# Linear attention feeding two split-precision MLPs: attention outputs produced feature by token, placed into the MLP's input rows by SBUF-to-SBUF transfers

## The diff under test

The attention output is made feature by token. In the values' share, `V` is now the stationary operand (48 columns for a head) and the masked scores `SM` move (128 columns); in the carried state's share, the decayed state `DC` is stationary and the queries move, one head at a time, so that `DP` and the two ACT copies that filled it are gone. The copy of `Y` to SBUF and the three transposes are gone. The even head of a pair lands on partitions 0 to 47, the odd one on 64 to 111. ACT and DVE split it into a new buffer `XA` (112 partitions x 512 for each part), and six transfers within SBUF for each step put the rows of `XA` into `X`, which holds high and low parts side by side; the rows of the first MLP's input weights are permuted on the host to match. The first MLP's blocks of a tile wait for these transfers (`x_laid`). On TensorE the two state matmuls (L292) now stand with the rest of the new state, without a semaphore between them, and new state and values' share come ahead of the four blocks of an iteration rather than between them; the sync engine loads keys, queries, values and decays in another order, and `V` has two buffers rather than three. The product of `newton_a` goes to the query buffer, and `RT` is gone.

```diff
...
 FB = D_FF // P
 BLOCKS = TILES * FB
 WCH = KT * P + D_MODEL
-VB = 3
+VB = 2
 GB = 4
 COUPLES = 2
 WORK = 4
...
 
         WH = sb("WH", [P, FB, WCH], F32R)
         WL = sb("WL", [P, FB, WCH], F32R)
-        XH = sb("XH", [P, 2, KT, TILE], F32R)
-        XL = sb("XL", [P, 2, KT, TILE], F32R)
+        X = sb("X", [P, 2, KT, 2, TILE], F32R)
+        XH, XL = X[:, :, :, 0, :], X[:, :, :, 1, :]
+        XA = sb("XA", [P, PAIRS, 2, STEP], F32R)
         T = sb("T", [P, COUPLES * WORK * 2 * TILE])
         GH = sb("GH", [P, GB, TILE], F32R)
         GL = sb("GL", [P, GB, TILE], F32R)
...
         LD = sb("LD", [P, 3, TILE])
         DEC = sb("DEC", [P, 2, PAIRS, STEP + 1])
         RS = sb("RS", [P, PAIRS, STEP])
-        RT = sb("RT", [P, PAIRS, STEP])
         QK = sb("QK", [P, 3, PAIRS, STEP])
         KN = sb("KN", [P, PAIRS, 2, DH])
         V = sb("V", [P, VB, D_MODEL])
         DC = sb("DC", [P, PAIRS, DH])
-        DP = sb("DP", [P, PAIRS, 2 * DH])
         SM = sb("SM", [P, 2, PAIRS, STEP])
-        YN = SM[:, 0, 0:KT, :].rearrange("p a n -> p (a n)")
         MASK = sb("MASK", [P, STEP])
         ONES = sb("ONES", [P, STEP])
         IDENT = sb("IDENT", [P, P])
...
         def h_bank(n):
             return bank[3 + n % 2] if n < BLOCKS else bank[4 + n % 4]
 
-        def x_parts(c):
-            b, off = (c // SPT) % 2, (c % SPT) * STEP
-            y = Y[:, 0:KT * STEP].rearrange("p (a n) -> p a n", a=KT)
-            return y, XH[:, b, :, off:off + STEP], XL[:, b, :, off:off + STEP]
+        Y4 = Y.rearrange("p (a n) -> p a n", a=PAIRS)
+
+        def x_place(c):
+
+            b, t = (c // SPT) % 2, slice((c % SPT) * STEP, (c % SPT + 1) * STEP)
+            for i, p in HALVES:
+                yield X[i * DH:(i + 1) * DH, b, :, :, t], XA[p:p + DH, 0:KT, :, :]
+                yield X[2 * DH:P, b, i, :, t], XA[p:p + 32, KT, :, :]
+                yield X[2 * DH + 16 * i:2 * DH + 16 * (i + 1), b, 2, :, t], XA[p + 32:p + DH, KT, :, :]
 
         def g_parts(n):
             return (x[:, n % GB:n % GB + 2, :].rearrange("p a n -> p (a n)") for x in (GH, GL))
...
                         e.wait_ge(S["state_made"], left(c - VB))
                 e.dma_start(V[:, c % VB, :], v[c]).then_inc(s_v[c % VB], 16)
 
+            def lay_x(c):
+                e.wait_ge(S["x_low"], c + 1)
+                for to, of in x_place(c):
+                    e.dma_start(to.bitcast(F32), of.bitcast(F32)).then_inc(S["x_laid"], 16)
+
             def load_w1(f):
                 if f >= RAW1:
                     e.wait_ge(S["w_low1"], f - RAW1 + 1)
...
             load_alpha(2)
             load_w1(1)
             load_w1(2)
-            load_kq(1)
             e.dma_start(CF[:, :], coef.to_broadcast([P, 6])).then_inc(S["coef"], 16)
             load_w1(3)
             load_v(1)
-            load_alpha(3)
-            load_w1(4)
-            load_w1(5)
-            load_kq(2)
-            load_w1(6)
-            load_v(2)
-            load_alpha(4)
-            load_w1(7)
-            load_w1(8)
-            load_kq(3)
-            load_w1(9)
-            load_v(3)
-            load_alpha(5)
-            load_w1(10)
-            load_w1(11)
-            load_kq(4)
-            load_w1(12)
-            load_w1(13)
-            load_v(4)
-            load_alpha(6)
-            load_w1(14)
-            load_w1(15)
-            for c in range(5, STEPS):
-                load_kq(c)
-                load_v(c)
+            for c in range(SPT + 2):
+                load_kq(c + 1)
+                if c:
+                    load_v(c + 1)
+                load_alpha(c + 3)
+                for f in range(4 + 3 * c, min(7 + 3 * c, FB)):
+                    load_w1(f)
+                if c:
+                    lay_x(c - 1)
+            for c in range(SPT + 1, STEPS):
                 if c + 2 < STEPS:
-                    load_alpha(c + 2)
-                if c % SPT == 2 and c >= 14:
-                    i = (c - 14) // SPT
+                    load_kq(c + 2)
+                    load_v(c + 2)
+                if c + 4 < STEPS:
+                    load_alpha(c + 4)
+                lay_x(c)
+                if c % SPT == 0 and c >= 12:
+                    i = (c - 12) // SPT
                     e.wait_ge(S["x2_out"], i + 1)
                     e.dma_start(x2_dram[i], XO[:, :]).then_inc(S["x2"], 16)
             e.wait_ge(S["x2_out"], 4)
...
                                      QK[p:p + DH, c % 2, j, :], start=True, stop=True)
                 m.then_inc(S["scored"], 1)
 
-            def state_half(c, i):
-                p = ODD * i
-                if not (carries(c) and leaves(c)):
-                    return
-                e.wait_ge(S["masked1"], c + 1)
-                if i:
-                    e.wait_ge(S["state0"], left(c) - c // SPB - 1)
-                e.matmul(G1[p:p + DH, 0:PAIRS * DH], IDENT[p:p + DH, p:p + DH],
-                         DC[p:p + DH, :, :].rearrange("p a n -> p (a n)"),
-                         start=True, stop=False).then_inc(S[f"state{i}"], 1)
-
             def new_state(c):
                 if not leaves(c):
                     return
                 e.wait_ge(s_v[c % VB], 16 * (c // VB + 1))
                 e.wait_ge(S["masked1"], c + 1)
                 if carries(c):
-                    e.wait_ge(S["state1"], left(c) - c // SPB - 1)
+                    for i, p in HALVES:
+                        e.matmul(G1[p:p + DH, 0:PAIRS * DH], IDENT[p:p + DH, p:p + DH],
+                                 DC[p:p + DH, :, :].rearrange("p a n -> p (a n)"), start=True, stop=False)
                 for h in range(HEADS):
                     p = ODD * (h % 2)
                     m = e.matmul(G1[p:p + DH, (h // 2) * DH:(h // 2 + 1) * DH], KN[:, h // 2, h % 2, :],
...
             def y_begin(c):
                 if not carries(c):
                     return
-                e.wait_ge(S["d_paired"], 2 * carried(c))
+                e.wait_ge(S["decayed_state"], carried(c))
+                e.wait_ge(S["decayed_q"], c + 1)
                 e.wait_ge(S["x_low"], c)
-                for a in range(PAIRS):
-                    m = e.matmul(Y[:, a * 2 * DH:(a + 1) * 2 * DH], QK[0:ROWS, c % 2, a, :],
-                                 DP[0:ROWS, a, :], start=a == 0, stop=False)
+                for j in range(PAIRS):
+                    for i, p in HALVES:
+                        m = e.matmul(Y4[p:p + DH, j, :], DC[p:p + DH, j, :], QK[p:p + DH, c % 2, j, :],
+                                     start=j == 0, stop=False)
                 m.then_inc(S["y_begun"], 1)
 
             def y_end(c):
...
                     e.wait_ge(S["y_begun"], carried(c))
                 elif c:
                     e.wait_ge(S["x_low"], c)
-                for h in range(HEADS):
-                    m = e.matmul(Y[:, h * DH:(h + 1) * DH], SM[:, h % 2, h // 2, :],
-                                 V[:, c % VB, h * DH:(h + 1) * DH],
-                                 start=not carries(c) and h == 0, stop=h == HEADS - 1)
+                for j in range(PAIRS):
+                    for i, p in HALVES:
+                        m = e.matmul(Y4[p:p + DH, j, :], V[:, c % VB, (2 * j + i) * DH:(2 * j + i + 1) * DH],
+                                     SM[:, i, j, :], start=not carries(c) and j == 0, stop=j == PAIRS - 1)
                 m.then_inc(S["y_made"], 1)
-
-            def transpose_y(c):
-                e.wait_ge(S["y_copied"], c + 1)
-                for j in range(KT):
-                    m = e.transpose(Y[:, j * STEP:(j + 1) * STEP], YN[:, j * P:(j + 1) * P], IDENT[:, :])
-                m.then_inc(S["y_turned"], 1)
 
             def block_in(n):
                 m, i, f = n // BLOCKS, n // FB, n % FB
                 b, h = i % 2, h_bank(n)
                 if m == 0:
                     e.wait_ge(S["w_low1"], f + 1)
-                    e.wait_ge(S["x_low"], (i + 1) * SPT)
+                    e.wait_ge(S["x_laid"], 96 * (i + 1) * SPT)
                     if n >= 2:
                         e.wait_ge(S["h_taken"], n - 1)
                 else:
...
             e.wait_ge(S["ident"], 1)
             e.wait_ge(S["ones"], 1)
             keep_warm(26)
+            for j in range(PAIRS):
+                e.matmul(Y4[:, j, :], IDENT[:, :], ONES[:, :], start=True, stop=True)
             transpose_k(0)
             keep_warm(5)
             scores(0)
+            new_state(0)
             y_end(0)
-            new_state(0)
             transpose_k(1)
             keep_warm(5)
-            for c in range(1, SPT):
-                transpose_y(c - 1)
+            for c in range(1, SPT + 1):
                 scores(c)
                 y_begin(c)
-                state_half(c, 0)
-                state_half(c, 1)
-                y_end(c)
-                new_state(c)
-                transpose_k(c + 1)
-            transpose_y(SPT - 1)
-            scores(SPT)
-            y_begin(SPT)
+                if c < SPT:
```

(102 more changed lines are left out.)

## The program it belongs to

```python
def _attn_ref(q, k, v, alpha):           # batch 4, heads 8, seq 768, head_dim 48
    state = zeros((B, H, D, D))
    for t in range(S):
        state = alpha[:, :, t, :, None] * state + einsum('bhd,bhe->bhde', k[:, :, t], v[:, :, t])
        y[:, :, t] = einsum('bhd,bhde->bhe', q[:, :, t], state)
    return y

def _moe_ref(x, w_in, w_out, a, b):      # 3072 tokens, d_model 384, d_ff 2048
    h = x @ w_in
    P = a[0] + a[1] * h + a[2] * h**2 + a[3] * h**3
    Q = 1.0 + abs(b[0]) * abs(h) + abs(b[1]) * h**2
    return (P / (Q + 1e-06)) @ w_out

def _moe2_ref(x, w_in, w_out):           # same sizes
    h = x @ w_in
    sp = where(h > 20.0, h, log1p(exp(minimum(h, 20.0))))
    return (h * tanh(sp)) @ w_out

# output = _moe2_ref(_moe_ref(attention by token, 384 features))
```

## The kernel as it stood

| What | Value |
|---|---|
| Median of 3 runs | 1014.82 us |
| The profiled execution's own time | 1011.59 us |
| Its span | 1009.7 us |
| TensorE matmul (PE) busy | 972.2 us, 96% |
| VectorE (DVE) busy | 930.6 us, 92% |
| ScalarE (ACT) busy | 714.6 us, 71% |
| GpSimd (POOL) busy | 35.0 us, 3% |
| Mean granted TensorE clock | 0.975 of full speed |
| DMA | 46.52 MB, mean 46 GB/s |

### One profiled run, no edit

The page is one execution under the profiler, slowest core; times in us unless marked ns, Lnnn a source line. Parts: engine busy times, 40 slices in busy tenths (PEclk is TensorE's granted clock), DMA queues, the critical chain, the costliest instruction groups (busy, mean ns, idle before and its releaser), DMA issues. The chain is left out here.

```text
span 1009.7 us, 14215 instructions
## 1 busy us (share of the span) xinstructions
PE 972.2 (96%) x5296; PEld 825.9 (82%) x5296; DVE 930.6 (92%) x979; ACT 714.6 (71%) x980; POOL 35.0 (3%) x29
## 2 busy tenths in 40 slices
PE   6898999999999999999999897999999999999997
PEld 6676878788787888777877676999999999999996
DVE  5989999899999999989899998999999999999995
ACT  3569888888888898888899974555565555555553
POOL 4540000000000000000000000000000000000000
PEclk8779999999999999999999998999999999999999
DMA  6641111121111211210004231001010010000000
GB/s 172 178 128 40 33 32 32 32 55 55 48 32 32 64 32 49 70 47 11 32 1 141 79 94 63 1 1 63 1 63 1 1 63 1 2 31 1 32 1 31
DMA packets 19315, 46.52 MB, mean 46 GB/s; under 512 B 2864, under 2 KB 9008, under 8 KB 19248
## 3 DMA queue, kind: packets, MB, share of 16 engines
q1 hardware_dynamic: 19248, 45.63, 15.6%
HBM read 36.18 MB, written 9.44 MB: 45 GB/s over the span
## 5 line engine op out<-in xcount | busy, mean ns | idle before, releaser
L358 PE MATMUL PS<-XH,WH 128*128 128x512 f32 x576 | 233.9, 406 | 6.9 <-ACT T L511 6.3
L360 PE MATMUL PS<-XH,WL 128*128 128x512 f32 x576 | 228.3, 396 | 0.0
L359 PE MATMUL PS<-XL,WH 128*128 128x512 f32 x576 | 227.7, 395 | 0.0
L535 ACT ACTIVATE GH<-T 128x1024 fp32r<-128x1024 f32 x96 | 102.3, 1066 | 89.6 <-DVE T L792 89.2
L385 PE MATMUL PS<-WH,GH 128*128 128x384 f32 x384 | 130.3, 339 | 7.6 <-issue 6.1
L358 PEld LDWEIGHTS PS<-XH,WH 128*128 128x128 f32 x576 | 109.2, 190 | 32.9 <-issue 12.9
L387 PE MATMUL PS<-WH,GL 128*128 128x384 f32 x384 | 130.2, 339 | 0.0
L386 PE MATMUL PS<-WL,GH 128*128 128x384 f32 x384 | 129.7, 338 | 0.0
L360 PEld LDWEIGHTS PS<-XH,WL 128*128 128x128 f32 x576 | 108.7, 189 | 24.2
L526 ACT ACTIVATE T<-T,CA 128x1024 f32<-128x1024 f32 x96 | 110.7, 1153 | 21.9 <-issue 10.7
L359 PEld LDWEIGHTS PS<-XL,WH 128*128 128x128 f32 x576 | 109.1, 189 | 18.5
(11 more groups left out here) (68 smaller groups left out, 1538.0 us busy)
## 6 DMA issues: line engine op xcount, KB each, us to landing
LD<-akq SPq DMA_DIRECT2D x48, 192.0 KB, 3.5
T<-w SPq DMA_DIRECT2D x16, 384.0 KB, 5.6
LD<-w SPq DMA_DIRECT2D x16, 384.0 KB, 3.1
LD<-akq SPq DMA_DIRECT2D x48, 96.0 KB, 2.1
V<-v SPq DMA_DIRECT2D x24, 192.0 KB, 3.6
x<-XO SPq DMA_DIRECT2D x6, 768.0 KB, 3.5
QK<-x SPq DMA_DIRECT2D x6, 768.0 KB, 4.5
y<-XO SPq DMA_DIRECT2D x6, 768.0 KB, 3.8
```

The costliest lines, as they stand in the source:

```text
L358: e.matmul(h, WH[:, f, wk], XH[:, b, k, :], start=k == 0, stop=False)
L359: e.matmul(h, WH[:, f, wk], XL[:, b, k, :], start=False, stop=False)
L360: last = e.matmul(h, WL[:, f, wk], XH[:, b, k, :], start=False, stop=k == KT - 1)
```

## Timing with the edit

The kernel now needs 1.6% less time.

The changed kernel took 997.06 us (median of 4 runs, 996.92 to 1001.0) against 1014.34 us before: a ratio of 0.9836, 95% interval 0.9806 to 0.9865, about 17.3 us faster. The forecast was 1007.6 us.

A forecast was written before the change was run, and what follows sets the result against it. TensorE was taken to set the pace narrowly above VectorE, so that only VectorE's idle time could be won: 9.7 + 1 - 3.5 = 7.2 us, giving 1007.6 us, range 1000 to 1014.

The forecast's parts named there:

- TensorE set the pace before: Attention beside first MLP, about 63 to 500 us: TensorE never idles, VectorE is busy 96.94 of 100 us.
- TensorE should lose about 1.5 us an iteration: Transposes (0.49 us) go, values' share takes 1.16 for 1.99 us, state matmuls may overlap; 25 us or more over 20 iterations.
- VectorE is the new floor: Attention beside first MLP: most of TensorE's saving can't reach the end, because VectorE keeps its work.
- the wait for the new state, 9.7 us: VectorE's wait, 1.45 us in an iteration, 9.7 us from 100 to 500 us, should vanish with state ahead of blocks.
- plus about 1 us: A further gain that may come from small waits on TensorE, about 1 us.
- The longer subtraction: VectorE's low-part subtraction grows from 384 to 512 elements, costing 0.18 us a step, 3.5 us over 20.
- The start breaks even: Ahead of the first block, the lone steps' shorter chain, perhaps 4 us, pays for six awaited transfers, about as much.
- The strongest way to the other side: Values' share behind the last mask and blocks awaiting transfers lose 0.4 us net in 20 iterations: about 1023 us; slower 0.11.

## Looking back

### Why the prediction was wrong

The forecast was 1007.6 us, 7.2 us faster; measured were 997.06 us, 17.3 us faster. The mechanism was right, its size was not. TensorE sets the pace of the stage where attention and first MLP share the engines, the change makes its work there shorter than VectorE's, and what can be won is the time for which VectorE had stood idle. The step that failed is the size of that time: it was put at 9.7 + 1 us, and it was 16.3 us, of which 15.8 us were won.

**TensorE set the pace before, VectorE a few per cent below it.** This held. With the scores of each step made twice, 0.90 us more TensorE work in each iteration, the kernel before took 19.3 us more, and its full iteration (one whose attention step both takes a state over and hands one on) rose from 23.15 to 24.04 us.

**TensorE should lose about 1.5 us an iteration.** It lost more, 2.15 us of a full one: with two VectorE operations left out of the changed kernel, TensorE had no gaps and an iteration took 21.00 us, against 23.15 us before. The order alone (state matmuls next to each other, attention work in fewer places) gave 0.86 us, since the kernel before with that order took 22.29 us: 0.45 us from the state matmuls, which the forecast had left unsized, and 0.37 us from the MLP's own matmuls, likely because fewer switches stand between them, which it had not named. The layout gave 1.29 us, of which the values' share is 0.79 us (1.80 us up to the next matmul with 128 columns of scores stationary, 1.01 us with 48 columns of values stationary) and the transposes 0.24 us. The forecast had taken the transposes at their shown duration, 0.49 us, and not at the distance to the next matmul. The Trainium skill, TensorEngine Tiling (Array Packing), "When to Use Tiling", names this very exchange of stationary and moving operand, with column tiles, where the moving side is at most 64 wide; here it was 48, and the trace agrees, 1.01 us for 1.80 us.

**VectorE is the new floor.** This was right, and it is the main cause of the measured size: TensorE's work of a full iteration went from 23.15 us to 21.0 us, below VectorE's 21.75 us, so VectorE sets the pace now and 1.40 of the 2.15 us show. From the scores of step 5 to those of step 23, 18 iterations, 404.5 us became 389.6 us. The 12 full ones brought 17.3 us of it and the six others gave 2.4 us back: VectorE needs 21.5 us for one of those, TensorE had needed 21.1 us, and what VectorE lacked there it had made up in its idle time of the full ones. Three numbers bear out that VectorE is the floor: it was busy for all 389.57 us of the 18 iterations; 0.90 us more TensorE work an iteration cost 1.3 us in these 18 and 2 to 4 us in all, where it had cost the kernel before 15.3 us and 19.3 us; and 1.2 us less VectorE work an iteration took 18 to 20 us off, with the full iteration at 21.00 us.

**VectorE can win only its idle time, and of that the wait for the new state, 9.7 us, plus about 1 us.** Here the prediction failed. The ceiling had been argued well, but its size was taken from one line of the waits instead of from the idle time of the stage. VectorE had been busy for 383.69 of those 400 us, so 16.3 us were to be had, and the changed kernel, with 0.5 us idle, took 15.8 of them. The wait for the new state was 9.7 us; another 6.4 us were waits for ScalarE, 2.5 us of them a single one at 493.77 us. Once TensorE runs ahead, these fall too, because they come down to TensorE's pace: they were gone in the changed kernel, and 6.1 us of such waits were back when VectorE got 1.2 us less work an iteration and TensorE set the pace again, with ScalarE's work as in the changed kernel. That the wait for the new state went is also not what made the time: the kernel before with only the new order no longer had it, and gained 6.0 us.

**The longer subtraction costs 3.5 us.** It was over-sized: up to the start of the next instruction it took 0.48 us on average before and 0.58 us now, 0.10 us a step and 2.0 us over 20 steps, not 0.18 us a step. Its time did not grow by a third with its columns, and the 0.53 us it was worked out from is the shown duration, which overlaps the next instruction.

**The start breaks even.** Its two terms, about 4 us for the shorter chain of the lone steps and as much for the transfers, had no row behind them, and no run measures the first. In the traces the first MLP block came 5.0 us later (68.47 us for 63.46 us), but usual runs hardly pay that. The medians differ by 17.3 us and the part behind the first block by 15.4 us in the traces, which, if that part takes as long in usual runs, leaves a start 1.9 us shorter, not 5.0 us longer: the profiled run of the changed kernel was 3.9 us above its median, that of the kernel before 2.8 us below its own. Nor are transfers needed for a late first block: in the kernel before with only the new order, which has no transfers, it came at 71.46 us, with a granted clock of 0.50 (1.2 GHz) from 40 to 70 us. The transfers do cost time there: the split of a step waited up to 5.36 us for the six transfers of the step before to leave the only `XA`, and with a second buffer the kernel took 2.7 us less (4.3 us by the ratios). What the start as a whole gained or lost stays open within a few us; by the medians, even was about right.

**The strongest way to the other side was that attention work ahead of the blocks, and the transfers, would stall TensorE.** TensorE did stall, but at no cost: from 100 to 490 us it waited 10.8 us in 15 places for the last mask, while VectorE, which made the mask, had no gap and set the pace. For transfers it waited nowhere there, and the new order is the reason: with values' share and new state put back between the blocks, TensorE stood idle ahead of the first block of four tiles, up to 2.39 us, ran at half clock (1.2 GHz) behind the two longest gaps, and the kernel took 4 to 7 us more. So the order is worth 6.0 us in the old layout, where it shortens TensorE's work, and about as much in the new one, where it covers the transfers.

The sum with the measured sizes: 15.8 us of idle time less 2.0 us, plus 1.0 us because VectorE's product for the queries, behind which the wait for the new state stood, now starts its successor 0.05 us sooner on average, is 14.8 us. Behind the first block the traces gained 15.4 us, and the medians differ by 17.3 us; the 0.6 us and 1.9 us between them are not accounted for.

### What to carry to other kernels

Where one engine is full and another stands a few per cent below it, size what a relief of the first may bring by the second engine's whole idle time in that stage (length of the stretch less its busy time), not by the one wait that the change seems to address. Compare before and after over the same work, not over the same stretch of time, and hold a difference ahead of the stage against the medians before giving it a cause. Then test which engine holds the pace by adding a known amount of harmless work to the first: all of it shows where the first engine sets the pace, and only what exceeds its slack where another does. When rows go through a transfer to the next stage, put work that doesn't need them in front of the first reader, and where the next write to the source waits for the transfer, give the source a second buffer.

### What the runs showed of the hardware

- Eight fp32 products of 128 columns with a 48-column stationary operand, even and odd heads on different halves of the output partitions, took 1.01 us up to the next matmul; eight of 48 columns with a 128-column stationary operand took 1.80 us, though they move 2.7 times fewer columns.
- Two state matmuls of 192 columns with a 48x48 stationary operand, one on partitions 0 to 47 and one on 64 to 111, took 0.46 us together next to each other without a semaphore; in two places they took 0.45 and 0.46 us.
- When TensorE stood idle for 2.39 us in an otherwise gapless stage, its clock fell to half: granted 1.00 from 407 to 408 us, 0.94 in the next microsecond and 0.50 (1.2 GHz) from 409 us on, and a 128x512 matmul was shown with 0.63 us for 0.39 us. Behind a gap of 1.73 us in the same kernel it was 0.50 as well, from 150 to 152 us.
- The issue of six transfers within SBUF kept the sync engine's queue for 3.84 to 5.33 us a step; the first reader that waited for them started 1.4 us after the end of the issue.
- VectorE instructions that follow each other without a gap start before the one ahead is shown to end: 0.60 us from start to start for 0.68 us shown (112x512).
